# Ten instead of seven tiles in the first chunk of the first overlapped body of an attention and MLP kernel

**Trace summary.** How to read it: one execution, slowest core, us unless ns; L and a number is a source line. 1 busy time by engine, 2 the same in 40 slices (tenths; PEclk the granted TensorE clock), 3 DMA queues, 4 the chain that set the end, 5 groups by cost and what they waited for, 6 DMA issues and landing times.

```text
span 702.3 us, 13094 instructions
## 1 busy us (share of the span) xinstructions
PE 691.6 (98%) x5507; PEld 662.1 (94%) x5507; DVE 408.4 (58%) x731; ACT 238.3 (34%) x436; POOL 82.4 (12%) x95
## 2 busy tenths in 40 slices
PE   8999999999999999999999999999999999999997
PEld 7988899999999999999999999999989999998997
DVE  7989955548656548556525233286563555556254
ACT  6556623315423415423303212273033205213310
POOL 1111000000000000000000312134032003203000
PEclk9999999999999999999999999999999999999999
DMA  8991221312211212210002304220030030001001
GB/s 235 297 292 33 83 65 53 96 55 76 69 56 56 89 55 86 59 42 2 35 1 79 113 1 165 70 103 1 34 102 1 1 120 17 1 32 37 1 1 70
DMA packets 28428, 48.84 MB, mean 70 GB/s; under 512 B 3040, under 2 KB 14528, under 8 KB 28368
## 3 DMA queue, kind: packets, MB, share of 16 engines
q1 hardware_dynamic: 25168, 43.27, 20.1%
q10 hardware_dynamic: 3200, 4.72, 1.9%
HBM read 38.54 MB, written 9.44 MB: 68 GB/s over the span
## 4 chain that ended last, share of the span: by engine, by line
PE 94%; DVE 3%; DMA 1%; ACT 1%; issue 1%; SPq 0%; DVEq 0%
PE ps_m L48 14%; PE ps_m L50 14%; PE ps_m L49 14%; PE psum L50 12%; PE psum L48 12%; PE psum L49 12%; PE ps_yu L809 4%; PE ps_sc L782 3%; PE ps_yu L831 1%; PE ps_m L704 1%; PE ps_m L762 1%; PE ps_sc L793 1%; PE ps_yu L693 1%; DMA v<-v_rows_dram 1%; PE ps_m L809 1%
## 5 line engine op out<-in xcount | busy, mean ns | idle before, releaser
L48 PE MATMUL ps_m<-uT_h,w_h 128*128 128x384 f32 x288 | 98.2, 341 | 0.8 <-DVE hid_l L513 0.8
L48 PE MATMUL ps_m<-hid_h,w_h 128*128 128x384 f32 x288 | 98.4, 342 | 0.0
L50 PE MATMUL ps_m<-hid_h,w_l 128*128 128x384 f32 x288 | 96.4, 335 | 0.0
L50 PE MATMUL ps_m<-uT_h,w_l 128*128 128x384 f32 x288 | 96.4, 335 | 0.0
L49 PE MATMUL ps_m<-uT_l,w_h 128*128 128x384 f32 x288 | 96.3, 334 | 0.0
L49 PE MATMUL ps_m<-hid_l,w_h 128*128 128x384 f32 x288 | 96.2, 334 | 0.0
L513 DVE SCALAR_TENSOR_TENSOR hid_l<-ps_m,hid_h 128x384 fp32r<-128x384 f32 x96 | 52.8, 554 | 58.5 <-ACT hid_h L42 58.5
L42 ACT ACTIVATE hid_h<-ps_m 128x384 fp32r<-128x384 f32 x96 | 46.6, 490 | 101.5 <-PE ps_m L50 101.4
L48 PE MATMUL psum<-w_sgT_h,vn_h 128*128 128x384 f32 x192 | 64.1, 334 | 0.0
L49 PE MATMUL psum<-w_sgT_l,vn_h 128*128 128x384 f32 x192 | 64.1, 334 | 0.0
L50 PE MATMUL psum<-w_sgT_h,vn_l 128*128 128x384 f32 x192 | 64.1, 334 | 0.0
(11 more groups left out here) (155 smaller groups left out, 1428.6 us busy)
## 6 DMA issues: line engine op xcount, KB each, us to landing
fkq<-fkq_dram SPq DMA_DIRECT2D x71, 224.0 KB, 3.0
v<-v_rows_dram SPq DMA_DIRECT2D x24, 256.0 KB, 4.3
w_raw<-moe_w_ch_dram SPq DMA_DIRECT2D x8, 576.0 KB, 6.4
x_dram<-stage ACTq DMA_DIRECT2D x8, 576.0 KB, 3.0
out_dram<-o_sb SPq DMA_DIRECT2D x24, 192.0 KB, 1.9
x_a<-x_dram SPq DMA_DIRECT2D x2, 1152.0 KB, 6.7
w_sgT_raw<-moe_w_sgT_dram SPq DMA_DIRECT2D x6, 384.0 KB, 6.3
x_b<-x_dram SPq DMA_DIRECT2D x2, 1152.0 KB, 7.5
```

What stands on the lines that cost most here:

```text
L48: nc.tensor.matmul(out, lh, rh, start=start, stop=False)
L50: return nc.tensor.matmul(out, ll, rh, start=False, stop=stop)
```

**Timings so far.**

| | us |
|---|---|
| time, median of 3 runs (lowest, highest) | 704.83 (702.9, 706.04) |
| time of the profiled execution | 704.04 |
| its span in the trace | 702.3 |
| TensorE matmuls busy | 691.6 (98%) |
| VectorE busy | 408.4 (58%) |
| ScalarE busy | 238.3 (34%) |
| GpSimd busy | 82.4 (12%) |
| VectorE busy in the 20 us from 60 to 80 us | 19.40 |
| ScalarE busy in the same 20 us | 15.01 |
| TensorE matmuls busy in the same 20 us | 17.66 |

**Reference program.**

```python
# linear attention with a decay gate: B, H, S, D = 4, 8, 768, 48
f = 1.0 / (1.0 + np.exp(-f_logit))
for t in range(S):
    state = f[:, :, t, :, None] * state + np.einsum('bhd,bhe->bhde', k[:, :, t], v[:, :, t])
    y[:, :, t] = np.einsum('bhd,bhde->bhe', q[:, :, t], state)
x = y.transpose(0, 2, 1, 3).reshape(B, S, 384)

# first MLP: U 768x32, V 32x768, w_ch1 384x1536, w_ch2 1536x384
h = x.transpose(0, 2, 1) @ U @ V
u = x + h.transpose(0, 2, 1)
x = u + np.maximum(u @ w_ch1, 0.0) @ w_ch2

# second MLP: gated, with a layer norm and a 768x768 product over the sequence
...
```

**Patch.** In the first body the 48 tiles are shared out anew: ten with the first chunk (seven ahead of its outputs, three behind) instead of seven (six and one), and 8, 8, 8, 7, 7 with the others instead of 8, 8, 8, 8, 9. In the first chunk VectorE runs `mask(6)` behind the third tile instead of ahead of the first, `scan(7)` behind the fifth instead of the first, `grow_k(7)` behind the sixth instead of the second; ScalarE's `seed(7)` comes behind the sixth instead of the second. Pieces 2 to 7 of the low weights move to other tiles. The later bodies keep their shares.

```diff
 BEFORE = (4, 5, 5, 5, 5, 5)
 BEHIND = (3, 3, 3, 3, 3, 4)
-FIRST_BEFORE = 6
+FIRST_BEFORE = (7, 5, 5, 5, 4, 4)
+FIRST_BEHIND = (3, 3, 3, 3, 3, 3)
...
         def share(b, c):
-            first = sum(BEFORE[:c]) + sum(BEHIND[:c])
-            middle = first + (FIRST_BEFORE if (b, c) == (0, 0) else BEFORE[c])
-            return bundles[first:middle], bundles[middle:first + BEFORE[c] + BEHIND[c]]
+            ahead, behind = (BEFORE, BEHIND) if b else (FIRST_BEFORE, FIRST_BEHIND)
+            first = sum(ahead[:c]) + sum(behind[:c])
+            middle = first + ahead[c]
+            return bundles[first:middle], bundles[middle:middle + behind[c]]
...
                 if (c, i) in ((0, 1), (0, 3)):
                     hi_of_w1(2 + i // 2)
-                if c == 0 and i > 3:
+                if c == 0 and 3 < i < 8:
                     hi_of_w2(i - 4)
-                if c == 1 and i == 0:
-                    hi_of_w2(3)
...
-                    if attending and (c or n == NC) and i == 1 and n + 1 < CHUNKS:
+                    if attending and (c and i == 1 or n == NC and i == 5) and n + 1 < CHUNKS:
                         seed(n + 1)
...
-            PIECES = {(0, 1): 2, (0, 4): 3, (0, 6): 4, (1, 1): 5, (1, 2): 6, (1, 3): 7}
+            PIECES = {(0, 3): 2, (0, 6): 3, (0, 8): 4, (1, 0): 5, (1, 1): 6, (1, 2): 7}
...
                     for item in UTS[3:6]:
                         evacuate(b, item)
-                    if n == NC:
-                        mask(n)
                 for i, item in enumerate(before):
                     evacuate(b, item)
-                    if n == NC and i == 0:
+                    if n == NC and i == 2:
+                        mask(n)
+                    if n == NC and i == 4:
                         scan(n + 1)
-                    if n == NC and i == 1 or c and goes_on and i == 0:
+                    if n == NC and i == 5 or c and goes_on and i == 0:
                         grow_k(n + 1)
```

**Forecast.** TensorE, busy 98% of the span, was taken as the bound. Removing 2.7 us of stops and adding 1.9 us was expected to save about 1 us, from 704.8 to 703.9 us, range 701.6 to 706.1 us.

**Effect.** New time over old: 0.9974, so close to no change.

The kernel after takes 702.78 us (median of 20 executions, 702.1 to 703.87). The kernel before, run beside it on the same chip, takes 704.56 us (20 executions, 702.9 to 707.88). The ratio is 0.9974, with a 95% interval from 0.9965 to 0.9983: 1.8 us less, between 1.2 and 2.5 us. The profiled execution took 702.42 us, with a span of 700.7 us.

A forecast was written before the change was run, and what follows sets the result against it.

The forecast's parts named there:

- The three old stops: TensorE, first chunk of first body: 0.82 us (bank freed late), 0.98 (ScalarE's output copy), 0.53 (next chunk's queries); all should go.
- A new stop of 0.5 us at the seventh tile: First body: TensorE reaches the seventh tile at 66.5 us; weight piece 2 is ready only at 66.9 us.
- the sixth piece (piece 5) is just ready: Second chunk of first body: TensorE asks for this low weight piece at about 81.5 us, when it is just ready.
- TensorE waits 1.3 us for the seventh (piece 6): Second chunk of first body: TensorE asks for this low weight piece at 83.2 us; VectorE has it at 84.4 us.
- New stops of 1.9 us against 2.7 removed: First body: new TensorE stops total 1.9 us; removed ones 2.3 us, or 2.7 with lost matmul overlap; about 1 us less.
- the 3.1 us spread of the three known times: Whole kernel before: its three known runs spread over 3.1 us, set beside a largest possible gain of 0.4%.
- The most that can be won is 2.7 us: Whole kernel: upper limit of the gain, 2.7 us or 0.4%; faster by over 0.5% got a chance of 0.05.

**Why the prediction was right: the stops came as counted, and a clock that fell behind them was not.**

**The main cause.** TensorE stands still for less time in the first overlapped body (where the first MLP of one batch runs beside the attention of the next): 2.33 us before, 1.52 after. The same work, from the scores of the body's first chunk to the first mixing matmul of the second body, takes 97.80 us before and 97.01 after (97.00 in a second trace of it). That is 0.8 us of the gain of 1.8. The rest, about 1 us, is that two of the removed stops (0.98 and 0.54 us, one behind the other) were followed in a part of the executions by a granted clock of 0.50, the 1.2 GHz level, for 3.4 us. In a profiled execution of before with this drop the same work took 99.32 us, 1.5 more. Where clocks were recorded, 28 of 68 executions of before had a mean clock of 0.998 or less (18 of 47 on one chip, 10 of 21 on a second; 26 of the 28 took over 704.6 us), and 1 of 31 of after.

**The sum.** In the first comparison, 20 executions of each kernel, before took 704.59 us and after 702.80 on average. By time, nine executions of before lie under 704 us (mean 703.42) and eleven above (mean 705.54). Their clocks were not recorded, so it is inferred that these are the groups that the clock tells apart elsewhere, and one of them, at 704.29 us, could belong to either. The lower group alone is 0.6 us above after, and 11/20 of the 2.1 us between the groups is 1.2 us: together the 1.8 us measured. In a later comparison, with clocks recorded, 10 of 21 executions of before and 1 of 11 of after had the low clock. The averages were 704.41 and 703.29 us: 0.54 us between the executions without a drop, and 10/21 x 1.51 - 1/11 x 1.52 = 0.58 us from the drops, 1.12 us in all. These splits add up by construction; what they show is the size of each part.

**The three old stops vanish: right.** No wait of 0.82, 0.98 or 0.53 us is left in the first body.

**A new stop of 0.5 us at the seventh tile, for the weight piece that VectorE makes behind the mask: right.** It is 0.46 us. In the kernel after VectorE has no gap from 57 to 69 us, so adding up start-to-start distances was enough. With the mask alone put back ahead of the first tile, the old stop returned (0.84 us), this one went, and the same work took only 0.42 us longer: on a full engine the order decides who waits, and about half of a removed stop came back at the next demand.

**At the second chunk's demand for the low weights, the sixth piece (piece 5) is just ready, and TensorE waits 1.3 us for the seventh (piece 6): right.** The profile shows 1.06 us idle for piece 6. The prediction counted a stop with the matmul overlap that it costs; in that measure, the distance between starts less the usual 0.17 us, it is 1.40 - 0.17 = 1.23 us, and at piece 5 it is 0.35 - 0.17 = 0.18 us. With only the shares of tiles changed and the pieces left where they were, the wait for piece 5 was 2.10 us and the kernel took 706.30 us, a ratio of 1.0023: the pieces had to move with the tiles.

**New stops of 1.9 us against 2.7 removed, about 1 us less in all: right for one trace, too small for the median.** The difference of 0.8 us was met (0.79 over the same work); the prediction rounded it up to 0.9 in its forecast of 703.9 us, against 702.78 measured. It took the 3.1 us spread of the three known times as noise and put nothing for a clock that falls. This is the step that fell short. The spread was two groups of executions, and the kernel before was in the upper one in about 28 of 68 recorded executions. "The most that can be won is 2.7 us" was wrong for the same reason: a stop can cost more than its own length. The trace of before that was read had a clock of 1.00 throughout, so nothing in it showed this; only the spread of the times hinted at it. That the forecast still lay within its range owes something to a range that reached 2.3 us below the forecast.

**Shown by taking the idling away.** With these two stops of before filled by matmuls whose results no one reads, none of eleven executions had a mean clock under 0.999, against ten of 21 of before at 0.998 or less. The filling was longer than the stops and made all that follows 0.9 us later, which no run takes apart from it. The granted clock in the drop was 0.50 in every window of 0.2 us inside it, and 1.00 around it. The Trainium skill, "TensorE: Matmul & The Clock Gate", section "What's actually happening", says that TensorE's clock is gated by how busy the engine has been, and is either 1.2 or 2.4 GHz; the trace agrees. Why the same two stops are followed by a drop in some executions and not in others stays open.

**The noise that is left.** The work between the two marks differs by 0.8 us, the executions without a drop by 0.54 to 0.6 us. The traces show two sources of jitter that are large enough for this: the landing of the first loads (0.7 us between two traces of before), and the end. From the start of the last addition to the end of the span it took 3.3 us in one trace of after and 4.75 in the other, although the two were within 0.1 us of each other until then.

**What to carry to other kernels.**

Where an engine off the critical path is full, as VectorE here at 19.4 of 20 us, write down for each of its results when it is ready and when it is asked for; moving work on the asking side means moving it on the full engine too, or the stop only changes its name. When the times of a kernel spread into groups, look at the mean clock of each execution before calling it noise: a short stop of TensorE may be followed by a few microseconds at half clock (3.4 us here, at a cost of 1.5), and a second profile can show what the first happened to miss. Helping a full VectorE with a large GpSimd instruction needs a look at the VectorE rows, which may grow by more than was taken off them (here by 4.0 us for 2.5 saved).

**What the hardware showed that was not expected.**

- Two stops of 0.98 and 0.54 us with three transposes between them, and in a kernel with only the tiles' shares changed one of 2.10 us, were followed by a granted clock of 0.50 for 3.4 us, in both traces with a drop. By the mean clock this came in a part of the executions only (28 of 68, and 7 of 12). With stops of 0.46 and 1.06 us, 18 us apart, it was 1 of 31; with 0.84 and 1.06 us, 21 us apart, 1 of 12; with 0.41 and 1.34 us, 5 us apart, none of 12.
- The drop costs about 1.5 us: the same work took 99.32 us with it and 97.80 without.
- A GpSimd subtraction of 128 x 1152 from SBUF took 2.7 to 2.8 us, where VectorE needs 1.35. During two of them VectorE's instructions with two SBUF inputs took 2.63 us instead of 0.68 and 3.36 instead of 1.35, and ended 0.55 and 1.22 us behind them; one with an input in PSUM kept its 0.55.
